# One matmul per token block for transposed rows and gate logits, and the expert counts in five wider matmuls

## The chip, the cores and the metric

The kernel runs as one program on one core of a Trainium2 chip. The metric is the device time of one execution in microseconds (us). Its engines are TensorE (PE for matmuls, PEld for loading a matmul's stationary operand), VectorE (DVE), ScalarE (ACT), GpSimd (POOL) and SyncE (SP, which issues DMAs here); each runs its own instruction list in order, and they wait for one another through semaphores.

## The reference, cut to what matters

Three layers follow one another on 4 sequences of 3072 tokens with 256 channels: a two-dimensional Fourier transform of which the real part is kept, a channel mix with squared ReLU and a sigmoid gate, and a mixture of experts (8 experts, capacity 384 tokens each).

```python
x = np.fft.fft(np.fft.fft(x, axis=1), axis=2).real          # _attn_ref
xk = mu_k * x + (1 - mu_k) * x_prev; xr = mu_r * x + (1 - mu_r) * x_prev
x3 = sigmoid(xr @ w_r) * (np.maximum(xk @ w_k, 0) ** 2 @ w_v)   # _moe_ref
logits = x3 @ w_gate                                        # _moe2_ref, N = 12288 tokens
expert_idx = np.argmax(logits, axis=1)
probs = softmax(logits - max)                               # gate_w = probs of the chosen expert
for i in range(N):                                          # in token order
    e = expert_idx[i]
    if counts[e] < capacity: disp[e, counts[e]] = x3[i]; pos[i] = counts[e]; counts[e] += 1
y = einsum(relu(einsum(disp, w1)), w2)
out[i] = gate_w[i] * y[expert_idx[i], pos[i]]               # kept tokens; the others stay zero
```

A token's slot is its rank among the tokens of its expert, so routing needs, for each token, its logits, the row of x3 and a running count. Once all 8 experts are full, later tokens change nothing.

## The kernel before

Phase 1 walks over tiles of 512 tokens (NTILE = 24). A tile n computes the hidden layer in 8 pieces `up(n, f)` (6 matmuls of 512 columns each; pieces 0 and 1 together as `first_ups`, L1079 and L1082), the gate `gate_in(n, h)` (6 matmuls for each half h), and 8 `down(n, f)` (12 matmuls each). ACT takes the ReLU (L612), DVE squares it (L843), ACT and DVE split the square into a high and a low part (L607, L838), since each fp32 product is made of three reduced-precision (fp32r) products in `product` (L287). The last four tiles of a sequence also carry the Fourier transform of the next one: `step1` (L970), `step2` (L983), `step3` (L995). They are called PAIRING, STEP1, STEP2 and STEP3 in the code.

x3 comes out as channels on partitions and tokens along the free axis. Routing tile n - 1 is done inside `before(n)`. PE, after `first_ups(n)`: `route_logits` (4 blocks of 128 tokens x 2 channel halves: the block of x3 stationary, 8 columns of `wg` moving, L1035), `route_rows` (8 transposes of 128x128 through the unit matrix into `tb`, three banks for four blocks, L1044), `gate_in(n, 0)`, `route_counts`, `gate_in(n, 1)`, `up(n, 2)`, `up(n, 3)`, `up(n, 4)`. `route_counts` (L1053, L1056) multiplies the one-hot table by a strictly lower triangle of ones (`earlier`) and by all ones (`ones`), 10 matmuls for the prefix inside the tile and 4 for the total. ACT copies the transposed rows out of PSUM (L601). DVE runs two chains of tiny dependent steps, each waiting for the one before: `route_choose` (maximum, difference, one-hot: L796 to L804) when the logits are there, and `route_place` (slot numbers, running base, "all full" flag: L818 to L829) when the counts are there. POOL then scatters the rows, with logits and token number behind them, into the DRAM table `dispatched` by indirect DMA (L498).

From tile 6 on every engine waits, after `before(n)`, for the flag of tile n - 1 (`walk`, L362) and leaves the loop when all experts are full; here 14 tiles are routed, and the fifteenth stops after its `before`. Phase 2 loads the rows of each expert (`got`, L408), turns them with PE transposes (L1366), and runs the two expert layers.

Nothing plans the order: it is the order in which each engine's block is written. The setup loads go through SP's queue: first x and the Fourier constants, then `load_weights` (L419 to L422, the last of them `wg`), `load_constants` (L412 to L415), the blanking of `dispatched` (L429), and `place_edge` (L398), which waits for ACT.

Of the kernel before, what the change touches and what calls it, by code (L numbers as in the profile page):

```python
# [18 lines left out]
P = 128  # L19
BATCH, SEQ, DIM, FF = 4, 3072, 256, 1024  # L20
EXPERTS, EFF = 8, 1024
# [16 lines left out]
DH = DIM // P  # L38
# [6 lines left out]
CHANNELS = list(range(P)) + [P] + list(range(DIM - 1, P, -1))  # L45
META = EXPERTS + 1
ROW = DIM + META
C3_COLS = 2 * SCOLS + 2 * SPECIAL
# [51 lines left out]
def build(nc, ins, out, cap):  # L100
# [26 lines left out]
    warm = sb("warm", [P, 3])  # L127

    got = sb("got", [P, 2, SP, ROW])

    with ExitStack() as before_up0_low:
# [15 lines left out]
    wr = ph("wr", [P, 2, DH, DIM], fp32r)  # L147
    wg = ph("wg", [P, DH, EXPERTS])
    mu_k = ph("mu_k", [P, DH])
# [8 lines left out]
    odd_copy = ph("odd_copy", [P, QUAD * SCOLS + N2])  # L158
    y = ph("y", [P, 2, SG, ROWS2])
    later_partner = y[:, :, :, :].rearrange("p o q r -> p (o q r)")[:, 0:FOLDED * DIM].rearrange("p (a d) -> p a d", a=FOLDED)  # L160
# [36 lines left out]

    tb = [banks[6], vb[0], vb[1]]
    lb = banks[7]
    lg = lb[:, 0:GRP * EXPERTS]  # L200
    prefix = lb[:, 64:64 + GRP * EXPERTS]
    total = lb[:, 128:128 + EXPERTS]

# [4 lines left out]
    wv_in = sem("wv_in")  # L208
    wg_in = sem("wg_in")
    third_in = sem("third_in")  # L210
# [51 lines left out]
    x3_done = sem("x3_done")  # L262
    lg_full = sem("lg_full")
    tr_full = sem("tr_full")
    row_copied = sem("row_copied")
# [13 lines left out]
    WV_HALVES = [slice(0, FT // 2), slice(FT // 2, FT)]  # L279
    ROUTE_STEPS = 14  # L280

# [99 lines left out]
    with ctx, phase1:  # L381
        block1 = nc.Block("phase1", no_gpsimd_drain=True)
        with block1 as block:

            @block.sync
            def _(sp):
# [78 lines left out]
            def _(pool):  # L465
# [3 lines left out]
                nc.gpsimd.memset(full[:, 0:2], 0).then_inc(routed, 2)  # L469
                pool.sem_inc(rows_free, 1)  # L470
                pool.wait_ge(consts_in, 16 * CONSTS)
                nc.gpsimd.tensor_copy(earlier[:, :], small[:, 0:P])
# [42 lines left out]
            def _(act):  # L515
# [177 lines left out]
            def _(dve):  # L693
# [88 lines left out]
                def route_choose(m):  # L782

                    k = [0]

                    def step(ins):
                        k[0] += 1
                        ins.then_inc(route_step, 1)
                        dve.wait_ge(route_step, m * ROUTE_STEPS + k[0] + 1)

                    logits = lg.rearrange("p (g e) -> p g e", e=EXPERTS)
                    shifted = rows[:, :, DIM:DIM + EXPERTS]
# [4 lines left out]
                    step(nc.vector.tensor_tensor(shifted, logits, top[:, :].unsqueeze(2).to_broadcast([P, GRP, EXPERTS]), ALU.subtract))  # L797
# [3 lines left out]
                    nc.vector.tensor_tensor(onehot[:, :, :], score[:, :, :], toprank[:, :].unsqueeze(2).to_broadcast([P, GRP, EXPERTS]),  # L801
                                            ALU.is_equal).then_inc(onehot_ready, 1)
                    step(nc.vector.tensor_copy(rows[:, :, ROW - 1], token[:, :]))
                    nc.vector.tensor_scalar(token[:, :], token[:, :], float(TOK), None, ALU.add).then_inc(route_step, 1)  # L804

                def route_place(m):

                    k = [6]

                    def step(ins):  # L810
# [12 lines left out]
                                                        over[:, :, :], ALU.mult, ALU.add))  # L823
                    step(nc.vector.tensor_tensor(pos[:, :, :], pos[:, :, :], onehot[:, :, :], ALU.mult))
                    step(nc.vector.tensor_reduce(slot_f[:, :], pos[:, :, :], AX.X, ALU.add))
# [129 lines left out]
            def _(pe):  # L955
# [52 lines left out]
                def first_dft():  # L1008
# [16 lines left out]
                    pe.wait_ge(tables, 1)  # L1025
                    pe.wait_ge(wg_in, 16)
# [12 lines left out]
                def route_rows(m):  # L1039
                    for g in range(GRP):  # L1040
                        if g == 3:
                            pe.wait_ge(row_copied, CREDIT + m * GRP + 1)
                        for h in range(DH):
                            done = nc.tensor.transpose(tb[g % 3][:, h * P:(h + 1) * P],  # L1044
                                                       x3[:, h, g * P:(g + 1) * P], ident)
                        done.then_inc(tr_full, 1)

                def route_counts(m):

                    pe.wait_ge(onehot_ready, m + 1)  # L1050
                    for g in range(GRP):
                        for before in range(g + 1):
                            mm(prefix[:, g * EXPERTS:(g + 1) * EXPERTS], (earlier if before == g else ones)[:, :],  # L1053
                               onehot[:, before, :], start=before == 0, stop=before == g)
                    for g in range(GRP):
                        done = mm(total, ones[:, :], onehot[:, g, :], start=g == 0, stop=g == GRP - 1)  # L1056
                    done.then_inc(counts_full, 1)

                def route(m):
                    route_logits(m)  # L1060
                    route_rows(m)
                    route_counts(m)
# [46 lines left out]
                def before(n):  # L1109
                    seq, stage = n // TILES + 1, stage_of(n)  # L1110
                    first_ups(n)
                    if n > 0:
                        route_logits(n - 1)
# [77 lines left out]
        he = sb("he", [P, 2, FT, cap], fp32r)  # L1191
        ye = sb("ye", [P, 2, SP, DIM])
        prob = sb("prob", [P, 2, SP, EXPERTS])
# [34 lines left out]
        with nc.Block("phase2") as block:  # L1228
# [26 lines left out]
            def _(act):  # L1255
# [13 lines left out]
                with act.Fori(0, EXPERTS // 2) as pair:  # L1269
                    for i in range(2):  # L1270
# [4 lines left out]
                        act.wait_ge(rows_in[i], 16 * (pair + 1))  # L1275
                        nc.scalar.activation(prob[:, i, :, :], got[:, i, :, DIM:DIM + EXPERTS], ACT.Exp).then_inc(prob_ready, 1)
                        for f in range(FT):
# [80 lines left out]
            def _(pe):  # L1358
                def turn(e, i, pair):

                    pe.wait_ge(rows_in[i], 16 * (pair + 1))
                    for h in range(DH):
                        if not isinstance(e, int):
                            pe.wait_ge(xe_ready, (e - 1) * DH + h + 1)
                        for j in range(SP):
                            done = nc.tensor.transpose(tbe[h][:, j * P:(j + 1) * P], got[:, i, j, h * P:(h + 1) * P], ident)  # L1366
                        done.then_inc(te_full, 1)
# [55 lines left out]
```

## Time and profile before

| | us |
|---|---|
| median of 3 runs | 660.05 (658.86 to 662.99) |
| profiled execution | 662.49 |
| its span | 659.2 |
| PE busy in it | 636.4 (97%) |
| DVE busy | 447.8 (68%) |
| ACT busy | 322.3 (49%) |
| POOL busy | 109.2 (17%) |
| mean granted TensorE clock | 0.989 |

The span is from the first to the last instruction of the profiled execution; 3.3 us of its time lie outside it. Busy shares are averages over two phases and several kinds of tiles. A matmul's own duration (start to modelled end) is longer than the distance from one to the next, because they are pipelined; what a stretch costs is read from the starts of its pieces in the chain that ended last.

### The profile page before, as it was taken

To read this page: it belongs to the slowest core of one execution; us is meant where nothing else is said; L and a number is where in the kernel's file an instruction comes from. 1 tells how busy PE (TensorE), PEld (TensorE's weight loads), DVE (VectorE), ACT (ScalarE), POOL (GpSimd) and SP (SyncE) were. 2 spreads that over 40 slices of the span, in tenths; PEclk is the share of its full clock that TensorE was granted. 3 is DMA by queue.
4 is the path that set the end of the run, shared out by engine and by line. 5 is a ranking of instruction groups with operands and counts; after the bars stand their busy time and mean duration, and the time that the engine had idled before them with its cause. 6 is when DMAs were issued, how large, how long until landed. Compare 5 with 4: busy or idle time off the path is not lost.

```text
span 659.2 us, 11078 instructions
## 1 busy us (share of the span) xinstructions
PE 636.4 (97%) x3708; PEld 544.6 (83%) x3708; DVE 447.8 (68%) x1004; ACT 322.3 (49%) x673; POOL 109.2 (17%) x104
## 2 busy tenths in 40 slices
PE   8989999999999999999999999999994999999996
PEld 5958888888888878888888888878883999999996
DVE  4468687977676577777877666587762766666771
ACT  1566445444535645535444435663543655555550
POOL 0520202020202001202020202020205111111111
PEclk9999999999999989999999999999998999999998
DMA  8936244231410014000000000032003654555000
GB/s 326 257 101 256 80 145 176 97 129 64 154 48 21 1 51 158 12 4 9 1 9 0 7 1 3 1 123 73 3 0 96 240 177 176 176 176 176 24 24 24
DMA packets 39295, 59.30 MB, mean 90 GB/s; under 512 B 4151, under 2 KB 30856, under 8 KB 39245
## 3 DMA queue, kind: packets, MB, share of 16 engines
q1 hardware_dynamic: 35404, 52.26, 24.1%
q0 software_dynamic: 3840, 6.42, 2.7%
q8 instruction: 25, 0.41, 0.3%
q14 instruction: 26, 0.20, 0.1%
HBM read 36.40 MB, written 26.58 MB: 96 GB/s over the span
## 4 chain that ended last, share of the span: by engine, by line
PE 88%; DVE 4%; ACT 4%; issue 2%; DMA 1%; POOL 0%; POOLq 0%; ACTq 0%; DVEq 0%
PE bank L287 65%; PE bank L1079 3%; PE bank L1035 3%; PE bank L983 3%; PE bank L970 3%; PE bank L995 3%; PE bank L344 2%; PE bank L1082 2%; PE bank L1044 2%; ACT xt L561 1%; PE bank L1366 1%; ACT rows L601 1%; DVE xk_raw L745 1%; DVE square L843 1%; DMA got<-dispatched 1%
## 5 line engine op out<-in xcount | busy, mean ns | idle before, releaser
L287 PE MATMUL bank<-k,wv 128*128 128x512 f32 x672 | 166.5, 398 | 0.0
L287 PEld LDWEIGHTS bank<-k,wv 128*128 128x128 f32 x672 | 125.7, 188 | 29.7
L287 PE MATMUL bank<-xk,wk 128*128 128x512 f32 x522 | 131.8, 399 | 0.0
L498 POOL DMA_INDIRECT dispatched<-rows,slot x56 | 64.7, 1156 | 400.0 <-DVE slot L826 387.2
L612 ACT ACTIVATE relu<-bank 128x512 f32<-128x512 f32 x116 | 67.7, 597 | 120.3 <-PE bank L287 68.3
L843 DVE TENSOR_TENSOR square<-relu 128x512 f32<-128x512 f32 x116 | 78.8, 690 | 67.4 <-ACT relu L612 60.8
L287 PEld LDWEIGHTS bank<-xk,wk 128*128 128x128 f32 x522 | 97.1, 188 | 22.5
L838 DVE TENSOR_TENSOR k<-square,k 128x512 fp32r<-128x512 f32 x115 | 78.9, 686 | 4.8 <-ACT k L607 4.8
L607 ACT ACTIVATE k<-square 128x512 fp32r<-128x512 f32 x115 | 72.0, 626 | 12.9 <-DVE square L843 12.9
L287 PE MATMUL bank<-down_w,he 128*128 128x256 f32 x576 | 70.9, 284 | 0.0
L287 PEld LDWEIGHTS bank<-down_w,he 128*128 128x128 f32 x576 | 69.6, 192 | 0.0
L1279 ACT ACTIVATE he<-bank 128x384 fp32r<-128x384 f32 x64 | 31.5, 492 | 61.6 <-PE bank L287 61.6
L1323 DVE SCALAR_TENSOR_TENSOR he<-bank,he 128x384 fp32r<-128x384 f32 x64 | 35.7, 557 | 30.1 <-ACT he L1279 30.1
L287 PE MATMUL bank<-xr,wr 128*128 128x512 f32 x180 | 50.2, 416 | 1.1 <-DVE xr L751 1.1
L1349 POOL DMA_INDIRECT out_rows<-ye,who x24 | 23.7, 986 | 118.7 <-DVE ye L1331 116.3
L287 PEld LDWEIGHTS bank<-xr,wr 128*128 128x128 f32 x180 | 32.5, 193 | 7.1 <-DVE xr L751 1.5
L1079 PE MATMUL bank<-xk,wk 128*128 128x512 f32 x120 | 33.4, 400 | 0.6 <-ACT xk L595 0.6
L287 PE MATMUL bank<-xe,up 128*128 128x384 f32 x192 | 34.0, 334 | 0.0
L630 ACT ACTIVATE gate_r<-bank 128x512 f32<-128x512 f32 x30 | 17.8, 597 | 32.7 <-PE bank L287 32.7
L287 PEld LDWEIGHTS bank<-xe,up 128*128 128x128 f32 x192 | 33.2, 188 | 0.0
L287 PE MATMUL bank<-xe,up_high 128*128 128x384 f32 x128 | 32.8, 337 | 0.0
L595 ACT ACTIVATE xr<-xr_raw 128x512 fp32r<-128x512 f32 x30 | 19.0, 633 | 25.8 <-DVE xr_raw L745 25.3
(117 smaller groups left out, 832.4 us busy)
## 6 DMA issues: line engine op xcount, KB each, us to landing
out_rows<-blank SPq DMA_DIRECT2D x16, 768.0 KB, 4.0
raw_up<-in_moe_w SPq DMA_DIRECT2D x8, 1024.0 KB, 5.2
raw_down<-in_moe_w SPq DMA_DIRECT2D x8, 1024.0 KB, 8.8
x_area<-in_x SPq DMA_DIRECT2D x12, 512.0 KB, 6.0
dispatched<-blank SPq DMA_DIRECT2D x1, 3180.0 KB, 20.9
got<-dispatched SPq DMA_DIRECT2D x8, 397.5 KB, 6.8
y<-in_x SPq DMA_DIRECT2D x6, 512.0 KB, 7.7
first_partner<-in_x SPq DMA_DIRECT2D x2, 512.0 KB, 7.7
```

Source lines behind the costliest of these rows:

```text
L287: done = nc.tensor.matmul(bank, w, x, start=first and i == 0, stop=last and i == len(terms) - 1)
L498: nc.gpsimd.indirect_dma_start(out=slots_dram, out_offset=bass.IndirectOffsetOnAxis(ap=slot[:, g:g + 1], axis=0), in_=rows[:, g, :], in_of ...
L607: nc.scalar.activation(k2_at(0, f), square[:, f % 2, :], ACT.Copy).then_inc(k2_high, 1)
L612: nc.scalar.activation(relu[:, f % 2, :], hb[f % 2][:, :], ACT.Relu).then_inc(hb_drained, 1)
L838: nc.vector.tensor_tensor(k2_at(1, f), square[:, f % 2, :], k2_at(0, f).bitcast(fp32), ALU.subtract).then_inc(squared, 1)
L843: nc.vector.tensor_tensor(square[:, f % 2, :], relu[:, f % 2, :], relu[:, f % 2, :], ALU.mult).then_inc(square_ready, 1)
L970: done = mm(bank[:, (a - lo) * P:(a - lo + 1) * P], x_own[:, a, channels], c_first[:, a, :], start=True, stop=True)
L983: done = mm(bank[:, (q - lo) * ZO:(q - lo + 1) * ZO], y[:, o, q, :], c_second[:, cols], start=True, stop=True)
L1079: mm(hb[f][:, :], wk[:, part, h, cut], xk[:, 0, h, :], start=h + part == 0, stop=False)
L1279: nc.scalar.activation(he[:, 0, f, :], hbe[f % 3][:, 0:cap], ACT.Relu).then_inc(he_high, 1)
L1323: nc.vector.scalar_tensor_tensor(he[:, 1, f, :], hbe[f % 3][:, 0:cap], 0.0, he[:, 0, f, :].bitcast(fp32), ALU.max, ALU.subtract).then_inc( ...
L1349: nc.gpsimd.indirect_dma_start(out=out, out_offset=bass.IndirectOffsetOnAxis(ap=who[:, i, j:j + 1], axis=0), in_=ye[:, i, j, :], in_offset ...
```

## The change

The gate weights are placed beside a unit matrix in one table `fan` of 136 columns: for channel half 0 `[unit, w_gate half 0]`, for half 1 `[w_gate half 1, unit]`. One fp32 matmul per token block and half, with the block of x3 stationary and `fan` moving, gives 128 transposed channels and that half's share of 8 logits. Rows are now 273 wide: 128 channels, logits of half 0, logits of half 1, 128 channels, token number. ACT copies 272 columns; DVE adds the two logit shares from the copied rows as a new first step. Each of the four blocks has its own bank, the fourth the one that also holds the counts. The one-hot table stands inside a padded one with 4 blocks of zeros before it and 1 behind it, so that 5 matmuls of 40 columns (the first with `earlier`, four with `ones` on ever later windows) accumulate all four prefixes and the total. `route_counts` moves behind `gate_in(n, 1)`. `fan` is filled by 4 DMAs where `wg` took 1. `y` now lies over `got` and `ye` (never live together).

```diff
-META = EXPERTS + 1
-ROW = DIM + META
+SPLIT = P + EXPERTS
+ROW = 2 * SPLIT + 1
...
-    onehot = ph("onehot", [P, GRP, EXPERTS], bf16)
+    padded = ph("padded", [P, 2 * GRP + 1, EXPERTS], bf16)
+    onehot = padded[:, GRP:2 * GRP, :]
+    logit = ph("logit", [P, GRP, EXPERTS])
...
-    tb = [banks[6], vb[0], vb[1]]
     lb = banks[7]
+    tb = [banks[6], vb[0], vb[1], lb]
+    counts = lb[:, 2 * SPLIT:2 * SPLIT + (GRP + 1) * EXPERTS]
...
-                    sp.dma_start(wg[:, :, :], ins["moe2_w_gate"].rearrange("(h p) e -> p h e", p=P)).then_inc(wg_in, 16)
+                    for h, lo in ((0, 0), (1, EXPERTS)):
+                        sp.dma_start(fan[:, h, lo:lo + P], ins["c_small"][:, 2 * P:3 * P]).then_inc(fan_in, 16)
+                    for h, lo in ((0, P), (1, 0)):
+                        sp.dma_start(fan[:, h, lo:lo + EXPERTS], ins["moe2_w_gate"][h * P:(h + 1) * P, :]).then_inc(fan_in, 16)
...
-                        act.wait_ge(tr_full, m * GRP + g + 1)
-                        nc.scalar.activation(rows[:, g, 0:DIM], tb[g % 3][:, 0:DIM], ACT.Copy).then_inc(row_copied, 1)
+                        act.wait_ge(rows_full, m * GRP + g + 1)
+                        nc.scalar.activation(rows[:, g, 0:2 * SPLIT], tb[g][:, 0:2 * SPLIT], ACT.Copy).then_inc(row_copied, 1)
...
-                    dve.wait_ge(lg_full, m + 1)
+                    dve.wait_ge(row_copied, CREDIT + GRP * (m + 1))
...
-                    step(nc.vector.tensor_reduce(top[:, :], logits, AX.X, ALU.max))
+                    step(nc.vector.tensor_tensor(logit[:, :, :], shifted, rows[:, :, SPLIT:SPLIT + EXPERTS], ALU.add))
+                    step(nc.vector.tensor_reduce(top[:, :], logit[:, :, :], AX.X, ALU.max))
...
-                def route_logits(m):
+                def route_rows(m):
                     pe.wait_ge(x3_done, DH * (m + 2))
                     for g in range(GRP):
+                        if tb[g] is lb:
+                            pe.wait_ge(routed, m + 2)
                         for h in range(DH):
-                            done = mm(lg[:, g * EXPERTS:(g + 1) * EXPERTS], x3[:, h, g * P:(g + 1) * P], wg[:, h, :],
-                                      start=h == 0, stop=h == DH - 1)
-                    done.then_inc(lg_full, 1)
-
-                def route_rows(m):
-                    for g in range(GRP):
-                        if g == 3:
-                            pe.wait_ge(row_copied, CREDIT + m * GRP + 1)
-                        for h in range(DH):
-                            done = nc.tensor.transpose(tb[g % 3][:, h * P:(h + 1) * P],
-                                                       x3[:, h, g * P:(g + 1) * P], ident)
-                        done.then_inc(tr_full, 1)
+                            done = mm(tb[g][:, h * SPLIT:(h + 1) * SPLIT], x3[:, h, g * P:(g + 1) * P], fan[:, h, :], start=True, stop=True)
+                        done.then_inc(rows_full, 1)
...
                     pe.wait_ge(onehot_ready, m + 1)
-                    for g in range(GRP):
-                        for before in range(g + 1):
-                            mm(prefix[:, g * EXPERTS:(g + 1) * EXPERTS], (earlier if before == g else ones)[:, :],
-                               onehot[:, before, :], start=before == 0, stop=before == g)
-                    for g in range(GRP):
-                        done = mm(total, ones[:, :], onehot[:, g, :], start=g == 0, stop=g == GRP - 1)
+                    for back in range(GRP + 1):
+                        done = mm(counts, (ones if back else earlier)[:, :], padded[:, GRP - back:2 * GRP + 1 - back, :].rearrange("p g e -> p (g e)"),
+                                  start=back == 0, stop=back == GRP)
                     done.then_inc(counts_full, 1)
...
                     gate_in(n, 0)
+                    gate_in(n, 1)
                     if n > 0:
                         route_counts(n - 1)
-                    gate_in(n, 1)
```

On PE, inside `before(1)` (all 14 routed tiles read alike), the list was this before, from the logits (`wg`) over the transposes (moving operand `small`, the unit matrix) and the first half of the gate (`xr,wr`) to the counts and the second half:

```order
L1035 MATMUL bank<-wg,x 128x8 [waits x3_done]
L1035 MATMUL bank<-wg,x 128x8 x7
L1044 MATMUL bank<-small,x 128x128 x6
L1044 MATMUL bank<-small,x 128x128 [waits row_copied]
L1044 MATMUL bank<-small,x 128x128
L287 MATMUL bank<-xr,wr 128x512 [waits gated,mixed]
L287 MATMUL bank<-xr,wr 128x512 x5
L1053 MATMUL bank<-onehot,earlier 128x8 [waits onehot_ready]
...
L1056 MATMUL bank<-onehot,ones 128x8 x4
L287 MATMUL bank<-xr,wr 128x512 x6
```

and is this in the changed kernel:

```order
L1045 MATMUL bank<-fan,x 128x136 [waits x3_done]
L1045 MATMUL bank<-fan,x 128x136 x5
L1045 MATMUL bank<-fan,x 128x136 [waits routed]
L1045 MATMUL bank<-fan,x 128x136
L291 MATMUL bank<-xr,wr 128x512 [waits gated,mixed]
L291 MATMUL bank<-xr,wr 128x512 x11
L1052 MATMUL bank<-padded,earlier 128x40 [waits onehot_ready]
L1052 MATMUL bank<-padded,ones 128x40 x4
```

Eight matmuls and eight transposes became eight matmuls, the wait for a row copy in their midst is gone, and 12 gate matmuls instead of 6 stand ahead of the wait for the one-hot table.

On DVE, at the same place, the chain that makes the one-hot table was this before, behind the last low part of the previous piece:

```order
L838 TENSOR_TENSOR k<-square,k 128x512 [waits k2_high,square_ready]
L796 TENSOR_REDUCE top<-bank 128x4 [waits route_step,rows_free,lg_full]
L797 TENSOR_TENSOR rows<-bank,top 128x4x8 [waits route_step]
L798 SCALAR_TENSOR_TENSOR score<-rows,small 128x32 [waits route_step]
L800 TENSOR_REDUCE toprank<-score 128x4 [waits route_step]
L801 TENSOR_TENSOR onehot<-score,toprank 128x32 [waits route_step]
```

and is this now:

```order
L846 TENSOR_TENSOR k<-square,k 128x512 [waits k2_high,square_ready]
L803 TENSOR_TENSOR logit<-rows 128x32 [waits route_step,rows_free,row_copied]
L804 TENSOR_REDUCE top<-logit 128x4 [waits route_step]
L805 TENSOR_TENSOR rows<-logit,top 128x4x8 [waits route_step]
L806 SCALAR_TENSOR_TENSOR score<-rows,small 128x32 [waits route_step]
L808 TENSOR_REDUCE toprank<-score 128x4 [waits route_step]
L809 TENSOR_TENSOR padded<-score,toprank 128x32 [waits route_step]
```

The chain has one step more, and it starts on ACT's fourth row copy (`row_copied`) instead of on PE's logits (`lg_full`).

## Rows read from the trace of the kernel before

**Rows 1.** The page: busy time, granted clock in 40 slices, chain by line.
```profile
PE 636.4 (97%) x3708; PEld 544.6 (83%) x3708; DVE 447.8 (68%) x1004; ACT 322.3 (49%) x673; POOL 109.2 (17%) x104
...
PEclk9999999999999989999999999999998999999998
...
PE 88%; DVE 4%; ACT 4%; issue 2%; DMA 1%; POOL 0%; POOLq 0%; ACTq 0%; DVEq 0%
```

**Rows 2.** Chain that ended last, third tile: start us, us, what.
```profile
99.82 1.68 PE bank L1035 x16
101.50 0.28 PE bank L1044 x2
...
101.87 0.39 ACT rows L601
102.26 0.04 issue
102.31 0.44 PE bank L1044 x2
102.74 1.39 PE bank L287 x6
104.14 0.25 PE bank L1053 x10
104.38 0.10 PE bank L1056 x4
```

**Rows 3.** The same chain: other fp32 matmuls, first of each kind.
```profile
138.88 1.78 PE bank L970 x16
173.31 1.32 PE bank L983 x12
206.20 1.78 PE bank L995 x16
```

**Rows 4.** Timeline of the last expert: start us, us, engine, line, operation.
```profile
626.99 8.70 PEld L287 LDWEIGHTS bank<-down_w,he 128*128 128x128 f32 x72
...
635.62 8.29 PEld L287 LDWEIGHTS bank<-xe,up 128*128 128x128 f32 x48
```

**Rows 5.** Timeline of ACT, DVE and PE in the third tile's routing.
```profile
99.62 1.09 ACT L612 ACTIVATE relu<-bank 128x512 f32<-128x512 f32 x2 [5.03 <-PE bank L1082]
100.98 0.63 ACT L607 ACTIVATE k<-square 128x512 fp32r<-128x512 f32 x1 [0.27 <-DVE square L843]
101.87 1.30 ACT L601 ACTIVATE rows<-bank 128x256 f32<-128x256 f32 x4 [0.26 <-PE bank L1044]
102.32 0.18 DVE L796 TENSOR_REDUCE top<-bank 128x4 f32<-128x32 f32 x1
102.54 0.19 DVE L797 TENSOR_TENSOR rows<-bank,top 128x32 f32<-128x32 f32 x1
103.21 0.19 DVE L801 TENSOR_TENSOR onehot<-score,toprank 128x32 bf16<-128x32 f32 x1
104.52 0.19 DVE L818 TENSOR_TENSOR pos<-bank,base 128x32 f32<-128x32 f32 x1 [0.83 <-PE bank L1056]
106.33 0.15 DVE L829 TENSOR_SCALAR full<-least 128x1 int32<-128x1 f32 x1
108.06 0.69 DVE L843 TENSOR_TENSOR square<-relu 128x512 f32<-128x512 f32 x1 [1.58 <-ACT relu L612]
```

**Rows 6.** Chain through a STEP3 tile and out of it.
```profile
210.78 0.88 PE bank L995 x8
212.07 0.60 ACT relu L612
```

**Rows 7.** Stretches: us, busy of PE, PEld, DVE, ACT, POOL, granted clock, DMA share, GB/s.
```profile
99.82:128.49 28.67, 28.57 (x149) 23.20 (x148) 24.33 (x50) 14.38 (x28) 4.68 (x4) 1.00 0.37 130
236.79:266.99 30.20, 30.20 (x149) 24.66 (x149) 21.92 (x47) 13.48 (x26) 4.67 (x4) 0.94 0.34 114
239.00:240.00 1.00, 1.00 (x8) 0.90 (x6) 0.83 (x3) 0.96 (x4) 0.00 (x0) 0.50 0.61 234
```

**Rows 8.** Chain at the end of phase 1.
```profile
489.71 1.68 PE bank L1035 x16
...
495.76 0.18 DVE slot L826
...
501.22 3.58 DMA dispatched<-rows,slot
504.87 4.06 DMA got<-dispatched
```

**Rows 9.** Timeline of the start: SP's issues, and who takes the data.
```profile
9.86 5.23 SPq L422 DMA_DIRECT2D wg<-in_moe_w_gate  x1
17.57 0.68 SPq L429 DMA_DIRECT2D dispatched<-blank  x1
24.50 5.05 POOL L477 TENSOR_TENSOR wk<-raw_wk,wk 128x512 fp32r<-128x512 f32 x4 [0.96 <-ACT wk L571]
37.09 0.92 SPq L398 DMA_DIRECT2D xt<-edge  x1
39.71 0.40 ACT L561 ACTIVATE xt<-xt 1x252 f32<-1x252 f32 x1
```

**Rows 10.** Stretches of the start, columns as in rows 7.
```profile
34.00:36.00 2.00, 2.00 (x14) 1.52 (x14) 1.28 (x4) 1.41 (x5) 2.00 (x2) 1.00 0.96 174
36.00:37.00 1.00, 1.00 (x4) 0.49 (x3) 0.29 (x1) 1.00 (x3) 1.00 (x1) 1.00 0.15 34
```

More of the change, by code:

```diff
@@ L127, in build @@
     warm = sb("warm", [P, 3])
+    with ExitStack() as before_got:
+        y = sb("y", [P, 2, SG, ROWS2], fp32, before_got)
     got = sb("got", [P, 2, SP, ROW])
+    ye = sb("ye", [P, 2, SP, DIM])
+    sb("y_end", [P, 2 * SG * ROWS2 - 2 * SP * (ROW + DIM)])
     with ExitStack() as before_up0_low:
@@ L147, in build @@
     wr = ph("wr", [P, 2, DH, DIM], fp32r)
-    wg = ph("wg", [P, DH, EXPERTS])
+    fan = ph("fan", [P, DH, SPLIT])
     mu_k = ph("mu_k", [P, DH])
@@ L158, in build @@
     odd_copy = ph("odd_copy", [P, QUAD * SCOLS + N2])
-    y = ph("y", [P, 2, SG, ROWS2])
     later_partner = y[:, :, :, :].rearrange("p o q r -> p (o q r)")[:, 0:FOLDED * DIM].rearrange("p (a d) -> p a d", a=FOLDED)
@@ L196, in build @@
     rb = banks[4:6]
-    tb = [banks[6], vb[0], vb[1]]
     lb = banks[7]
-    lg = lb[:, 0:GRP * EXPERTS]
-    prefix = lb[:, 64:64 + GRP * EXPERTS]
-    total = lb[:, 128:128 + EXPERTS]
+    tb = [banks[6], vb[0], vb[1], lb]
+    counts = lb[:, 2 * SPLIT:2 * SPLIT + (GRP + 1) * EXPERTS]
+    prefix = counts[:, 0:GRP * EXPERTS]
+    total = counts[:, GRP * EXPERTS:]
     second_in = sem("second_in")
@@ L208, in build @@
     wv_in = sem("wv_in")
-    wg_in = sem("wg_in")
+    fan_in = sem("fan_in")
     third_in = sem("third_in")
@@ L262, in build @@
     x3_done = sem("x3_done")
-    lg_full = sem("lg_full")
-    tr_full = sem("tr_full")
+    rows_full = sem("rows_full")
     row_copied = sem("row_copied")
@@ L279, in build @@
     WV_HALVES = [slice(0, FT // 2), slice(FT // 2, FT)]
-    ROUTE_STEPS = 14
+    ROUTE_STEPS = 15
     def product(pe, bank, operands, first=True, last=True):
@@ L470, in _ @@
                 pool.sem_inc(rows_free, 1)
+                nc.gpsimd.memset(padded[:, :, :], 0.0)
                 pool.wait_ge(consts_in, 16 * CONSTS)
@@ L789, in step @@
                         dve.wait_ge(route_step, m * ROUTE_STEPS + k[0] + 1)
-                    logits = lg.rearrange("p (g e) -> p g e", e=EXPERTS)
-                    shifted = rows[:, :, DIM:DIM + EXPERTS]
-                    dve.wait_ge(lg_full, m + 1)
+                    shifted = rows[:, :, P:SPLIT]
+                    dve.wait_ge(row_copied, CREDIT + GRP * (m + 1))
                     dve.wait_ge(rows_free, m + 1)
                     dve.wait_ge(route_step, m * ROUTE_STEPS + 1)
-                    step(nc.vector.tensor_reduce(top[:, :], logits, AX.X, ALU.max))
-                    step(nc.vector.tensor_tensor(shifted, logits, top[:, :].unsqueeze(2).to_broadcast([P, GRP, EXPERTS]), ALU.subtract))
+                    step(nc.vector.tensor_tensor(logit[:, :, :], shifted, rows[:, :, SPLIT:SPLIT + EXPERTS], ALU.add))
+                    step(nc.vector.tensor_reduce(top[:, :], logit[:, :, :], AX.X, ALU.max))
+                    step(nc.vector.tensor_tensor(shifted, logit[:, :, :], top[:, :].unsqueeze(2).to_broadcast([P, GRP, EXPERTS]), ALU.subtract))
                     step(nc.vector.scalar_tensor_tensor(score[:, :, :], shifted, 0.0, rank.unsqueeze(1).to_broadcast([P, GRP, EXPERTS]),
@@ L800, in route_choose @@
                     step(nc.vector.tensor_reduce(toprank[:, :], score[:, :, :], AX.X, ALU.max))
-                    nc.vector.tensor_tensor(onehot[:, :, :], score[:, :, :], toprank[:, :].unsqueeze(2).to_broadcast([P, GRP, EXPERTS]),
+                    nc.vector.tensor_tensor(onehot, score[:, :, :], toprank[:, :].unsqueeze(2).to_broadcast([P, GRP, EXPERTS]),
                                             ALU.is_equal).then_inc(onehot_ready, 1)
@@ L806, in route_place @@
                 def route_place(m):
-                    k = [6]
+                    k = [7]
                     def step(ins):
@@ L823, in route_place @@
                                                         over[:, :, :], ALU.mult, ALU.add))
-                    step(nc.vector.tensor_tensor(pos[:, :, :], pos[:, :, :], onehot[:, :, :], ALU.mult))
+                    step(nc.vector.tensor_tensor(pos[:, :, :], pos[:, :, :], onehot, ALU.mult))
                     step(nc.vector.tensor_reduce(slot_f[:, :], pos[:, :, :], AX.X, ALU.add))
@@ L1025, in first_dft @@
                     pe.wait_ge(tables, 1)
-                    pe.wait_ge(wg_in, 16)
+                    pe.wait_ge(fan_in, 16 * 2 * DH)
                     pe.wait_ge(wk_split, len(WK_PIECES))
@@ L1112, in before @@
                     if n > 0:
-                        route_logits(n - 1)
                         route_rows(n - 1)
@@ L1191, in build @@
         he = sb("he", [P, 2, FT, cap], fp32r)
-        ye = sb("ye", [P, 2, SP, DIM])
         prob = sb("prob", [P, 2, SP, EXPERTS])
@@ L1275, in _ @@
                         act.wait_ge(rows_in[i], 16 * (pair + 1))
-                        nc.scalar.activation(prob[:, i, :, :], got[:, i, :, DIM:DIM + EXPERTS], ACT.Exp).then_inc(prob_ready, 1)
+                        nc.scalar.activation(prob[:, i, :, :], got[:, i, :, P:SPLIT], ACT.Exp).then_inc(prob_ready, 1)
                         for f in range(FT):
@@ L1365, in turn @@
                         for j in range(SP):
-                            done = nc.tensor.transpose(tbe[h][:, j * P:(j + 1) * P], got[:, i, j, h * P:(h + 1) * P], ident)
+                            done = nc.tensor.transpose(tbe[h][:, j * P:(j + 1) * P], got[:, i, j, h * (SPLIT + EXPERTS):h * (SPLIT + EXPERTS) + P], ident)
                         done.then_inc(te_full, 1)
```

1 line of the change is left out of this document (removed).

## The prediction

> **What bounds the kernel now.** I read the page first: PE is busy for 97% of the span, and 88% of the chain that ended last is PE [rows 1]. So a microsecond taken out of PE's list is a microsecond of the end, as long as what PE then waits for comes earlier too. Next I read the chain through one plain tile (the third, from 99.82 us) for what routing costs on PE, as distances between the starts of its pieces. The logits take 1.68 us for 8 matmuls, each recorded twice, so 0.105 us a record [rows 2]. The transposes run from 101.50 to 102.74, 1.24 us, and 0.34 us of that is a stall: PE waits until ACT has copied the first block (0.39 us) out of a bank that the fourth block needs [rows 2]. The counts take 104.14 to 104.48, 0.34 us for 14 small matmuls [rows 2]. Together PE spends 2.92 + 0.34 = 3.26 us a tile on routing, on the path, in 14 tiles.
>
> Then the timeline of ACT and DVE at the same place [rows 5]: both have gaps there, so the question is only whether they deliver the one-hot table before PE asks for it.
>
> **The new row matmuls.** Per tile 8 fp32 matmuls, stationary 128x128, 136 columns moving. The trace has close relatives: `step1` with 128 columns, 16 records in 1.78 us, 0.111 a record; `step2` with 129 columns, 12 in 1.32, 0.110; `step3` with 96 or 120 columns, 16 in 1.78, 0.111 [rows 3]. With 8 columns it is 0.105 [rows 2]. That the price hardly moves from 8 to 129 columns says that up to there the loading of the stationary block sets it. Each record of an fp32 matmul streams its columns twice (two records of 0.111 for 128 columns fit four streams at 2.4 GHz: 4 x 128 / 2.4 = 213 ns of 222), so 136 columns stream for 0.113 us a record, just above the load.
> - Lower bound: 0.111, the 128-column row.
> - Upper bound: 0.127. The down matmuls of phase 2 stream 256 columns once, at (635.62 - 626.99) / 72 = 0.120 us [rows 4]; scaled by 272/256 that is 0.127.
> - Taken: 0.111 x 136/128 = 0.118, since the 128-column row is the same kind of matmul. 16 records: 1.89 us (1.78 to 2.03).
>
> So the stretch of 2.92 us becomes 1.89: **1.03 us less a tile**. The stall of 0.34 is inside that sum; with four banks for four blocks nothing waits there. The new wait for `routed` before the fourth block asks for the flag of the tile before, which was written 22 us earlier (it comes about 6.5 us after a tile's rows start [rows 5]).
>
> The Trainium skill, in "FP8 and Floating Point Precision", says that a true fp32 product takes four passes through the array; by that rule alone 136 columns would be 4 x 136 / 2.4 = 227 ns a matmul and 1.81 us a tile, an estimate. The rows with 128 columns bear the four passes out and lie 4% above it.
>
> **The counts.** 14 matmuls of 8 columns in 0.34 us are 0.024 us each [rows 2]. 40 columns stream for 0.017 us, less than that. Lower bound 5 x 0.024 = 0.12; upper bound, if loading and streaming add up, 5 x 0.041 = 0.21. Taken: 0.13, **0.21 us less**. Both together 1.24 us a tile.
>
> **The new wait.** The one-hot table now hangs on ACT's fourth copy. With T the start of the rows (99.82): ACT's high part k ends at T + 1.79, and the first copy then waited 0.26 for PE [rows 5]. Now block 0 is there at T + 0.47, so the copies follow ACT's own work at about T + 1.71 (neighbours on ACT overlap by some 0.1). Four copies of 256 columns took 1.30, with 0.385 for one, so 0.305 apart; 16 more columns add at most 0.013 each. They end at T + 1.71 + 3 x 0.318 + 0.40 = T + 3.06. DVE's steps are 0.222 apart (102.32 to 102.54) and the one-hot step takes 0.19 [rows 5]: add, maximum, difference, score, rank, one-hot end at T + 3.10 + 5 x 0.222 + 0.19 = T + 4.40. Before, it was ready at 103.40, T + 3.58, so it comes 0.82 us later.
> PE gets there at T + 1.89 + 2 x 1.40 = T + 4.69, because both gate halves (1.39 each [rows 2]) now stand ahead. Slack 0.25 us after a 0.04 signal: no stall, but little cover. In the old order, with one half ahead, PE would have waited 1.1 us.
> Behind it: counts end at T + 4.82 (before T + 4.66), and DVE's `route_place` with the flag, from 104.52 to 106.48 before, ends at T + 6.8. DVE's next work, the square of piece 2, waited 1.58 us for ACT's ReLU and began at T + 8.24 [rows 5]; PE's pieces behind the counts come 1.24 earlier, so it can begin at T + 7.0. DVE is free 0.2 us before that. Likewise the flag that PE needs to go on after `up(n, 4)` is there at T + 6.8, and PE reaches it at T + 4.82 + 3 x 1.40 = T + 9.0.
>
> **Where PE is not the path.** In a STEP3 tile (two of them) PE hands over to ACT and DVE at 210.78 + 0.88, and up to there PE alone is the chain [rows 6]. ACT was released by that very matmul and not by its own backlog, and its and DVE's work before it hangs on the same PE pieces, so these tiles keep the 1.24 too; I take off 0.15 in all for the thin slack.
>
> **The last routed tile.** There the path is not PE but the slot numbers: `slot` at 495.76 with T = 489.71, and then scatter and reload [rows 8]. By the times above slots are ready 0.16 later after T than before. So 13 tiles give and the 14th takes. Rows of 1092 instead of 1060 bytes add 3% to the scatter (3.58) and to the first reload (4.06) where data moves: at most 0.2, taken 0.1.
>
> **The start.** `fan` needs 4 DMAs for 1, with 128 KB of unit matrices, and the blanking grows by 96 KB. SP already sat 5.23 us on `wg` [rows 9]. The DMA engines are full until about 36.2 us, at some 174 to 205 GB/s [rows 10], so 224 KB push their end by 1.1 us to about 37.3. The first to feel it is the edge row, issued at 37.09 and needed at 39.71 [rows 9]. That is covered. The constants are needed by POOL, which had to wait 0.96 for ACT anyway [rows 9]. Cost 0; without cover, up to 1.
>
> **Sum.** 13 x 1.24 = 16.1; less 0.16, 0.15 and 0.1: 15.7 us. Against the profiled execution's 662.49 that is 646.8. That execution lies 2.4 above the median of the three runs, 660.05, so for a median I forecast 660.05 - 15.7, rounded: **644.5 us**. The price bounds alone give 13 x 0.18 = 2.3 either way (1.78 or 2.03 for the rows, 0.12 or 0.21 for the counts): 643 to 647.5. The three runs themselves spread by 4 us.
>
> **Rivals.**
> *The one-hot table comes late.* If the four copies do not overlap (4 x 0.40) and ACT or DVE is half a microsecond later than I place it, PE stands at the counts in every tile. It decides once the table comes after T + 4.69; each 0.1 us beyond costs 1.3 us. Late by 0.3 to 0.7: 648.5 to 653.5. For it: slack of only 0.25 out of a sum of ten terms. Against: the copies did overlap. 15%.
>
> *The clock does not fall.* After the first STEP3 tile the granted clock was 0.50 (1.2 GHz instead of 2.4) from about 239 to 242 us, while transposes ran after PE had waited 0.93 us for x3, and that tile took 30.20 us where a plain one takes 28.67 [rows 7]. If the fall does not come, because the transposes are gone, another 1.5 us go: 643. Against: all other tiles ran the same transposes at 1.00, and the idle time before them stays. 20%.
> The Trainium skill, "TensorE: Matmul & The Clock Gate", part 4, says that transposes do not count as activity for the clock; by that rule the change helps here. This trace agrees in one tile and contradicts it in the others, where nothing was idle before.
>
> *The start slips.* If the extra DMAs hold SP as `wg` did (5.23 more), the blanking ends near 41 and the edge row behind it; 2 to 3 us come back: 647. 4%.
>
> *Slower: load and stream of the wider matmul do not overlap.* 136 columns stream just longer than the stationary load, and in fp32 both go in two parts. If each record paid for both, 0.105 + 0.113 = 0.218, the rows would cost 3.49 us a tile: 0.57 more than before, less 0.21 for the counts, 13 times: 664.7. It decides at 3.13 / 16 = 0.196 a record. Against: 129 columns at 0.110 show the overlap. 4%. With other mishaps that eat the whole gain, 5% for slower.
>
> *The change does not shorten PE's list as it says*, because what went was hidden: excluded for most of it, since the pieces stand in the chain end to end [rows 2]. 2%.
>
> **Numbers.** The forecast proper (643 to 647.5) has 54%, the clock case 20% at 643, late table 15%, start 4%, no gain 2%, slower 5%. The range 641 to 650.5 takes in the price bounds, the clock case with the runs' spread below, and the milder half of the late table above; about 2 in 10 lie outside. A difference under 1% (6.6 us) is about what a measurement of this kernel cannot tell from none. Faster by over 1% (below 653.4): 0.92; within 1%: 0.04; slower by over 1%: 0.04.
>
> **What would show it.** In the chain of a plain tile: the `fan` matmuls as 16 records in 1.78 to 2.03 us with no ACT piece in between; then 12 gate matmuls in 2.8; 5 counts matmuls in 0.12 to 0.21, with no DVE step ahead of them. From T to T of plain tiles: 27.4 us instead of 28.67. DVE's first routing step near T + 3.1. Wrong if a `padded` step of DVE stands in the chain in every tile, if a `fan` record is above 0.13, if 39 to 46 us shows a wait for the edge row, or if DVE's later squares release PE.

## The result and the profile after

| | before | after |
|---|---|---|
| median | 661.52 us (4 runs) | 641.59 us (4 runs, 641.32 to 641.90) |
| profiled execution | 662.49 | 641.74 |
| its span | 659.2 | 639.9 |
| distance from plain tile to plain tile | 28.67 | 27.36 |

The ratio is 0.9689 (95% interval 0.9626 to 0.9753), 19.9 us less in the medians. Run again beside 19 runs of the kernel before (median 662.55), the changed kernel had 642.35, ratio 0.9692 (0.9651 to 0.9734). So faster, as forecast; the time lies at the lower end of the stated range, and the gain is 20 us, not 15.7. Set against the 660.05 that the forecast started from, the ratio means 639.5, below the range.

The chain that ended last, third tile (start us, us, what), answers to [rows 2]:

```profile
97.83 1.85 PE bank L1045 x16
99.69 2.80 PE bank L291 x12
102.49 0.14 PE bank L1052 x5
...
125.19 1.85 PE bank L1045 x16
```

The reader is to see four pieces end to end with nothing of ACT or DVE between them: 1.85 us where logits, transposes and stall took 2.92, and 0.14 where the counts took 0.34; from 97.83 to 125.19 is one tile, 27.36 us.

The timeline of the other engines at the same place answers to [rows 5]:

```profile
99.00 0.63 ACT L615 ACTIVATE k<-square 128x512 fp32r<-128x512 f32 x1 [0.27 <-DVE square L851]
99.53 1.25 ACT L609 ACTIVATE rows<-bank 128x272 f32<-128x272 f32 x4
100.81 0.19 DVE L803 TENSOR_TENSOR logit<-rows 128x32 f32<-128x32 f32 x1 [0.39 <-ACT rows L609]
101.93 0.19 DVE L809 TENSOR_TENSOR padded<-score,toprank 128x32 bf16<-128x32 f32 x1
102.66 0.19 DVE L826 TENSOR_TENSOR pos<-bank,base 128x32 f32<-128x32 f32 x1 [0.25 <-PE bank L1052]
104.79 0.69 DVE L851 TENSOR_TENSOR square<-relu 128x512 f32<-128x512 f32 x1 [0.17 <-ACT relu L620]
```

With T = 97.83, the first routing step of DVE begins at T + 2.98, the one-hot table ends at T + 4.29, and PE is at the counts at T + 4.66. DVE's wait for the next ReLU has shrunk from 1.58 to 0.17 us, and it still waits: it is not late.

The granted clock in the stretches behind the two STEP3 tiles (columns as in rows 7), the first of which had 0.50 in [rows 7]:

```profile
229.00:233.00 4.00, 3.39 (x23) 3.11 (x24) 3.66 (x6) 2.60 (x8) 0.00 (x0) 1.00 0.61 201
233.00:237.00 4.00, 3.97 (x22) 2.94 (x21) 3.08 (x18) 1.97 (x5) 0.00 (x0) 1.00 0.00 0
417.00:421.00 4.00, 3.98 (x23) 3.09 (x21) 3.27 (x11) 2.38 (x6) 0.00 (x0) 1.00 0.55 180
```

Where the difference of the two profiled executions lies, by the start of the first hidden pieces of each tile in the two timelines: the first of them comes 0.7 us earlier (68.2 and 67.5); 13 tiles take 400.8 us for 418.6, 17.75 less; the rest, 0.9 less; and 1.4 us lie outside the span. A second trace of the changed kernel (`after_again`) has the same 400.8 for the 13 tiles, but its first piece comes at 68.7 and its rest takes 172.4 us, as in the kernel before (172.5), so nothing shows that the 0.7 and the 0.9 come from the change. Of the 13 tiles, eleven give 1.28 to 1.32 each, the tile behind the first STEP3 tile 2.38 (28.86 for 31.24), and the one behind the second 1.08.

### The profile page after: what moved, and what is told of

It is laid out like the page before. It is cut to its first block, busy times and chain, and to the rows that moved or that the text cites. A ratio compares the mean times of both kernels' runs of the same rounds, so it can differ in the third digit from the quotient of the medians.

```text
span 639.9 us, 10620 instructions
## 1 busy us (share of the span) xinstructions
PE 618.6 (97%) x3470; PEld 530.1 (83%) x3470; DVE 452.6 (71%) x1018; ACT 320.2 (50%) x673; POOL 108.6 (17%) x105
## 4 chain that ended last, share of the span: by engine, by line
PE 88%; DVE 5%; ACT 3%; issue 2%; DMA 1%; POOL 0%; POOLq 0%; DVEq 0%; ACTq 0%
PE bank L291 66%; PE bank L1045 4%; PE bank L1075 4%; PE bank L991 3%; PE bank L978 3%; PE bank L1003 2%; PE bank L348 2%; PE bank L1078 2%; ACT xt L569 1%; PE bank L1360 1%; DVE square L851 1%; DVE xk_raw L753 1%; ACT xk L603 1%; ACT xt L559 1%; DVE xt L742 1%
## 5 line engine op out<-in xcount | busy, mean ns | idle before, releaser
L291 PE MATMUL bank<-xr,wr 128*128 128x512 f32 x180 | 45.9, 403 | 1.1 <-DVE xr L759 1.1
L865 DVE TENSOR_TENSOR x<-gate_r,bank 128x512 f32<-128x512 f32 x28 | 19.0, 686 | 18.3 <-PE bank L291 18.2
```

The lines of the kernel that those rows point to most:

```text
L291: done = nc.tensor.matmul(bank, w, x, start=first and i == 0, stop=last and i == len(terms) - 1)
```

## The experiments

**The two parts apart.** `rows_only`:

```diff
-                    for back in range(GRP + 1):
-                        done = mm(counts, (ones if back else earlier)[:, :], padded[:, GRP - back:2 * GRP + 1 - back, :]...
+                    for g in range(GRP):
+                        for before in range(g + 1):
+                            mm(prefix[...], (earlier if before == g else ones)[:, :], onehot[:, before, :], start=before == 0, stop=before == g)
+                    ... (and the 4 matmuls of the total, as before)
```

> The changed kernel with the old 14 small counts matmuls put back; everything else as changed. If the two parts add and PE is the path, the counts stretch is 0.34 us again, a plain tile 27.57 us instead of 27.36, and the median 2.7 us above the changed kernel: about 644.3. Rival: the counts are hidden behind something in the new order (or the wider counts matmuls had a hidden cost), then it is within 1 us of the changed kernel.

Measured 645.32 us, ratio to the kernel before 0.9746 (0.9727 to 0.9765), plain tile 27.59.

`counts_only` is the reverse edit of the kernel before: the padded table and the loop over `back`, logits and transposes as they were.

> The kernel before with only the counts changed: padded one-hot table, 5 matmuls of 40 columns, in the old place between the gate halves. If the parts add: 0.21 us a tile, 2.7 us below the kernel before (658.8 against 661.5), a plain tile 28.46 us. Rival: the new matmuls are not the cheap part and nothing moves.

Measured 658.61, ratio 0.9944 (0.9924 to 0.9964), plain tile 28.44. Its chain (start us, us, what):

```profile
100.29 1.68 PE bank L1038 x16
101.97 0.28 PE bank L1047 x2
...
103.22 1.40 PE bank L289 x6
104.62 0.14 PE bank L1055 x5
```

The 5 wide matmuls take 0.14 us in the old place too. The parts add: 0.9746 x 0.9944 = 0.9691, and 0.23 us a tile in either direction for the counts. The rival of each is refuted. `counts_only` still has the fall of the clock (1.00 behind the first STEP3 tile, 0.64 from 432 to 436 us behind the second) and `rows_only` has none, and neither has `old_order`, so it is the edit of the rows that took it away. The median of `counts_only` lies 4.5 us below that of the kernel before beside it (663.13), where 13 tiles give 3.0; both have the fall in some runs and not in others.

**The order.** `old_order`:

```diff
                     gate_in(n, 0)
-                    gate_in(n, 1)
                     if n > 0:
                         route_counts(n - 1)
+                    gate_in(n, 1)
```

> The changed kernel with the counts back between the two gate halves. The one-hot table is ready 4.3 us after the rows start, and PE would now stand at the counts 3.25 us after it. Theory (the late one-hot table is real and the moved gate half is its cover): PE waits about 1.1 us in every tile, plain tile 28.4 us, 13 x 1.1 = 14 us slower, 655 to 657. Rival (the move was not needed, the table comes early enough or later work gives the wait back): within 2 us of 641.6.

Measured 660.05, ratio 0.9955 (0.9936 to 0.9974): 18 us slower than the changed kernel, plain tile 28.61. Its timeline, and its chain behind it:

```profile
103.95 0.19 PE L1052 MATMUL bank<-padded,earlier 128*128 128x40 bf16 x1 [1.07 <-DVE padded L809]
```
```profile
103.70 0.20 DVE padded L809
103.91 0.05 issue
103.95 0.29 PE bank L1052 x5
```

PE stands 1.07 us before the counts, and the 5 matmuls then take 0.29 instead of 0.14. In the changed kernel their first weight load runs while the last gate matmul is still draining (PE's gate row ends at 102.49):

```profile
102.32 0.10 PEld L1052 LDWEIGHTS bank<-padded,earlier 128*128 128x128 bf16 x1 [0.27 <-DVE padded L809]
```

Behind a wait, nothing in front of them is left to overlap with. Together that is 1.25 us a tile, 16.3 in 13 tiles; the expected 655 to 657 was missed by 3 us, of which this explains 2 and the scatter of start and end can be the rest. In tiles, the change without its one line on the order gains 0.06 us each (28.61 for 28.67).

**How thin the cover is.** `more_steps1` and `more_steps3` add one or three copies to DVE's chain:

```diff
                     step(nc.vector.tensor_tensor(logit[:, :, :], shifted, rows[:, :, SPLIT:SPLIT + EXPERTS], ALU.add))
+                    step(nc.vector.tensor_copy(score[:, :, :], logit[:, :, :]))     # once, or three times
```

> The changed kernel with one more dependent DVE step (a copy, 0.22 us) in the chain that makes the one-hot table. The trace of the changed kernel has the table at 4.3 us after the rows start and PE at the counts at 4.66, slack about 0.35. Theory: the step is covered on PE and costs only the 0.2 us of the last tile, 641.8, no difference. Rival: the chain is already on the path somewhere, then +0.22 x 13 = 2.9 us.

Measured 643.12, ratio 0.9694 (0.9657 to 0.9731), plain tile 27.43: 0.07 more.

> The same with three more steps, 0.67 us. Theory: slack of 0.35 is used up, PE waits 0.32 us in 13 tiles and the last tile pays 0.67: +4.8 us, 646.4. If the chain had ample cover as before the change: +0.7 only. If every step were on the path: +8.7.

Measured 650.31, ratio 0.9798 (0.9761 to 0.9834), plain tile 27.87: 0.51 more. In its chain ACT and DVE now stand in front of the counts:

```profile
103.89 0.20 DVE padded L812
104.09 0.04 issue
104.14 0.29 PE bank L1055 x5
```

The two agree: 0.22 - 0.07 and 0.67 - 0.51 leave a cover of 0.15 to 0.16 us. The start times had said 0.37 (4.66 - 4.29). What lies between is the overlap shown above: PE takes up the counts at 102.32, not at 102.49, and the table ends at 102.12, which after the signal of 0.04 leaves 0.16. So the medians came out above the theory's 641.8 and 646.4. That three steps cost 8.7 us, the figure of "every step on the path", is chance: 13 x 0.51 = 6.6, the last tile 0.67, and the rest, 1.4, is about what start and end scatter by.

**The price of the row matmuls.** `double_rows` issues each twice:

```diff
-                        for h in range(DH):
+                        for h in (0, 1, 0, 1):
                             done = mm(tb[g][:, h * SPLIT:(h + 1) * SPLIT], x3[:, h, g * P:(g + 1) * P], fan[:, h, :], start=True, stop=True)
```

> The changed kernel with every row matmul issued twice into the same place (the second overwrites the first): 16 more fp32 matmuls of 136 columns a tile, in 14 tiles. If they are on the path at the price read from the changed kernel (16 records in 1.85 us): +1.85 us in 13 tiles, 24 us, 665.6. If the late one-hot table's slack absorbs part: less. The granted clock should show no fall behind the STEP3 tiles, since only 136-column matmuls are added.

Measured 667.64, ratio 1.0068 (1.0043 to 1.0092), plain tile 29.21, exactly 1.85 more. It is 26 us and not 24, as it would be if the last tile pays as well, whose slots also wait for the rows (14 x 1.85 = 25.9).

**Who lets the clock fall.** Four kernels. `plain_mm` is the kernel before without transposes:

```diff
-                            done = nc.tensor.transpose(tb[g % 3][:, h * P:(h + 1) * P],
-                                                       x3[:, h, g * P:(g + 1) * P], ident)
+                            done = mm(tb[g % 3][:, h * P:(h + 1) * P], x3[:, h, g * P:(g + 1) * P], ident, start=True, stop=True)
```

> The kernel before with its 8 transposes a tile written as plain fp32 matmuls against the same unit matrix. Cost by the rows of 128 columns: 16 records x 0.111 = 1.78 us for 0.90 of transposes plus 0.34 of stall, which should go since ACT is early enough then: +0.54 us a tile, 13 times, +7 us, 668. If it is the transposes that let the granted clock fall behind the first STEP3 tile, that tile shows 1.00 throughout; if it is the idle time before them, the clock falls here too.

Measured 670.76, ratio 1.0130 (1.0112 to 1.0148), plain tile 29.32 (0.65 more; the 16 records take 1.89 us). The clock fell all the same:

```profile
244.00:248.00 4.00, 4.00 (x27) 3.30 (x27) 1.14 (x7) 1.21 (x4) 0.00 (x0) 0.63 0.02 5
```

`short_first` puts matmuls as short as the old logits in front of the new rows:

```diff
                     for g in range(GRP):
+                        for h in range(DH):
+                            mm(tb[0][:, 0:EXPERTS], x3[:, h, g * P:(g + 1) * P], fan[:, 0, P:SPLIT], start=True, stop=True)
+                    for g in range(GRP):
                         if tb[g] is lb:
```

> The changed kernel with 8 matmuls of 8 columns a tile (as the old logits) put in front of the row matmuls, results overwritten. Cost 1.68 us x 13 = 22 us, 663.5. It tells what lets the granted clock fall behind the STEP3 tiles in phase 1: if it is the old short logits matmuls after the idle time (the transposes were cleared by the kernel with plain matmuls, which still fell), the fall comes back at 240 to 245 us or at 440 us in the trace, with mean clocks of 0.985 to 0.989 in the timed runs; if it is something else, the clock stays at 1.00 there and 0.990 in the mean, as in the kernel with doubled row matmuls.

Measured 668.91, ratio 1.0076 (1.0052 to 1.0100), plain tile 29.15, 1.79 more: 1.69 in the short matmuls themselves and 0.11 in the rows behind them, which now take 1.96. That makes 14 x 1.79 = 25 us without a fall, not the 22 expected. The fall is back behind both STEP3 tiles, and four of the seven runs have a mean clock of 0.985 (669.3 to 669.5 us, but one 668.9), the other three 0.990 (667.2 to 667.6):

```profile
240.00:244.00 4.00, 4.00 (x22) 4.00 (x22) 1.61 (x3) 1.85 (x5) 0.00 (x0) 0.60 0.33 123
...
436.00:440.00 4.00, 3.48 (x22) 3.00 (x22) 3.84 (x7) 2.20 (x4) 0.00 (x0) 0.85 0.52 156
```

`double_rows`, which adds as much work in matmuls of 136 columns, has 1.00 there and 0.990 or more in all six runs. And `wide_logits` is the kernel before with 128 columns for its logits, transposes kept:

```diff
-    wg = ph("wg", [P, DH, EXPERTS])
+    wg = ph("wg", [P, DH, P])                    # columns 8 to 127 set to zero
...
-                            done = mm(lg[:, g * EXPERTS:(g + 1) * EXPERTS], x3[:, h, g * P:(g + 1) * P], wg[:, h, :],
+                            done = mm(lg[:, g * P:(g + 1) * P], x3[:, h, g * P:(g + 1) * P], wg[:, h, :],
```

> The kernel before with one edit: the logits matmuls take 128 columns (the 8 gate columns and 120 of zeros) instead of 8, transposes and counts as they were. By the price of plain fp32 matmuls of 128 columns (16 records in 1.89 us) a tile costs 0.2 us more: 28.88 us, 2.7 us in 13 tiles. If the short logits matmuls are what lets the granted clock fall behind the STEP3 tiles, the clock shows 1.00 there and every timed run has a mean of 0.989 to 0.992, and the median is then 0 to 1 us from the kernel before (2.7 lost, 2 to 4 won back). If the transposes or the idle time alone do it, the fall stays and the median is 2.7 us above it.

Measured 659.52, ratio 0.9961 (0.9941 to 0.9981), 3.0 us below the kernel before, with 0.990 to 0.992 in all ten runs:

```profile
236.00:240.00 4.00, 3.90 (x29) 3.48 (x30) 3.69 (x11) 2.13 (x6) 0.00 (x0) 1.00 0.59 193
240.00:244.00 4.00, 4.00 (x31) 3.12 (x30) 2.01 (x13) 1.39 (x3) 0.80 (x1) 1.00 0.00 0
```

The wait for x3 behind the first STEP3 tile is there as before:

```profile
235.86 2.05 PE L1036 MATMUL bank<-wg,x 128*128 128x128 f32 x16 [0.92 <-DVE x L858]
```

The same wait stands in the changed kernel (0.92) and in `double_rows` (0.92), which have no fall either, and in the kernel before (0.93), `plain_mm` (0.91) and `short_first` (0.92), which have one. Among these kernels the fall follows the 8-column matmuls behind that wait, not the transposes, and not the wait alone. It does not come each time: `plain_mm` and the kernel before have none behind the second STEP3 tile of their traces. Why short matmuls let the clock fall, no run here shows.

The price was forecast wrong: a plain tile takes 28.63 us, not 28.88 but 0.04 less than before. The wide logits take 1.78 for 1.68, and the first transposes behind them 0.23 for 0.28; part of what short matmuls cost stands in the piece behind them, here and in `short_first`. Matmuls with 120 columns of zeros cost nothing in a tile, and the kernel is faster without the fall.

**Rows wider, nothing else.** `wide_rows`:

```diff
-META = EXPERTS + 1
+META = EXPERTS + 9
```

> The kernel before with only its rows widened from 265 to 273 numbers (8 zeros more), as the change has them: 3% more in the blanking, the scatter and the reload. Theory: within 0.5 us of the kernel before, since only the last tile's scatter and the first reload are exposed. Rival: a wider row aligns or costs otherwise in the scatter or at the start, then over 1 us either way.

Measured 662.29, ratio 0.9983 (0.9958 to 1.0008): no difference.

**The changed kernel again.**

> The changed kernel once more, beside the kernel with a kept clock and other runs of the kernel before: 641.6, with no fall of the granted clock in phase 1, and 19 to 22 us below the kernel before, depending on how many of that one's runs have a fall (663 with, 660 without).

Measured 642.35, as told above.

**A kept clock at the change of phases.** `warm_tail`:

```diff
+                def last():
+                    route(NTILE - 1)
+                    pe.wait_ge(routed, NTILE + 2)
+
-                walk(pe, before, after, lambda: route(NTILE - 1))
+                walk(pe, before, after, last)
+                keep_warm_with(10, ident, small[:, 0:3 * P])
```

> The changed kernel with 10 matmuls of 384 columns against the unit matrix behind PE's last work of phase 1, results unused, so that PE stays busy while the last rows are scattered and read back. In the changed kernel the granted clock is 0.50 from about 483.7 to 493.5 us and the first turn, the four warming matmuls and the start of the first expert run at it; the stretch from the rows' arrival to the second expert took 13.4 us. If the clock holds, the 6 turning matmuls take 0.66 instead of 1.54, the warming ones 1.7 instead of 2.56 and the first expert pieces 0.3 less: 2 us, 639.6. If the 2 us of idle time that remain before the rows arrive let it fall all the same, or ACT and DVE set the pace there: 641.6, or up to 0.7 more because the phases change later.

Measured 644.30, ratio to the kernel before 0.9723 (0.9680 to 0.9766): 2 us slower than the changed kernel, though the mean clock rose to 0.996. Its timeline:

```profile
482.66 8.41 PE L348 MATMUL bank<-small 128*128 128x384 f32 x20 [2.08 <-issue]
...
491.49 0.85 PE L1365 MATMUL bank<-small,got 128*128 128x128 f32 x6 [0.42 <-PEq L387]
...
493.45 4.71 POOL L1339 TENSOR_TENSOR down_w<-raw_down,down_w 128x1024 fp32r<-128x1024 f32 x2
493.75 2.12 DVE L1305 TENSOR_SCALAR prob_sum<-prob_sum 128x3 f32<-128x3 f32 x1
495.99 2.20 DVE L1308 CAST who<-got 128x3 uint32<-128x3 f32 x1
498.71 0.61 PE L291 MATMUL bank<-xe,up_high 128*128 128x384 f32 x2 [1.50 <-DVE he L1322]
```

The warming ended at 491.1 and held the turn of the first rows, which begins at 488.87 in the changed kernel, until 491.49: ten matmuls took 8.4 us, nearly half of that at the lower clock (0.59 in the mean from 483 to 487 us). The turn itself took 0.85 instead of 1.54. A further 1.50 us went to a DVE that came late: its copy of the token numbers (L1308) took 2.20 us beside POOL's subtraction, 0.14 in the changed kernel, where it comes after that. My "up to 0.7 more" was a third of it. The changed kernel stays the best one run.

## Why the prediction was right and where it was not

**The sum of a tile held.** Rows forecast 1.89 (1.78 to 2.03), measured 1.85, 0.116 a record; the counts forecast 0.13, measured 0.14; T to T forecast 27.4, measured 27.36. `rows_only`, `counts_only` and `double_rows` confirm each price by itself. The gain of a plain tile was 1.31 and not 1.24: 0.04 of it is the row price, 0.03 the pieces between.

**The step that failed is the clock.** I took its fall for a feature of one tile of one run, priced it at 1.5 us, gave it 20%, and left it out of the sum. The kernel before has it in most executions: behind the first STEP3 tile in its own trace, behind both in that of `wide_rows`. Of its 19 runs beside `wide_logits`, the five with a mean clock of 0.990 have spans of 657.5 to 658.6 us, median 658.0; those with 0.983 to 0.985 have 660.8 to 663.1; the median of all 19 is 660.6. The four runs of the changed kernel beside them have 640.4 to 641.9, median 640.6. So of the 20.0 us between the spans, 17.4 are there when the clock does not fall, and 2.6 are the clock, which stood at nothing in the sum. With these 2.6 the forecast gain of 15.7 would have been 18.3.

The price of one fall was near: the tile behind the first STEP3 tile took 31.24 us before and 29.96 in `wide_logits`, 1.28 for the fall, and in `wide_rows` 32.69, 2.73 for a longer one. The 1.5 was the distance to a plain tile, of which 0.25 stays without a fall. What was not asked is how often it comes. The reason given for it was wrong too. I tied the fall to the transposes, and the Trainium skill ("TensorE: Matmul & The Clock Gate", part 4) would have it so, since it says that transposes do not count as activity; `plain_mm` falls without one, and `wide_logits` keeps the clock with all of them, so this kernel's runs speak against that reading. The spread of the first three times, 658.86 to 662.99, was the hint: the changed kernel, in which the fall is gone, repeats within 0.6 us (641.32 to 641.90) and within 1.4 the second time.

**What is left of the 20 us.** Eleven tiles at 1.30 and two at 1.09 make 16.5 us, where the forecast had 16.1 less 0.15. That leaves about 1 us of the 17.4 without a place; start and end vary by that much between traces of one kernel.

**The base and the range.** The forecast started from 660.05, the median of three runs, of a kernel whose median over 19 was 662.55. And its sum does not give its inner range: 644.5 with 2.3 either way is 642.2 to 646.8, not 643 to 647.5.

**The deductions.** The two STEP3 tiles gave 1.28 each, like the others, but the tiles behind them gave 1.10 (2.38 less the 1.28 of the fall) and 1.08, so 0.4 in all was lost there and not 0.15; no run here says by what. 0.1 for wider rows: no difference in `wide_rows`. 0.16 for the last tile: from its first hidden piece to the end it is 172.5 us before and 171.6 and 172.4 in two traces of the changed kernel, too scattered to tell. Start: the first hidden piece began at 67.2 to 68.9 us in the thirteen profiles beside that of the kernel before (68.2), 67.2 and 67.3 being kernels with the old load, so nothing is to be read from the 0.7.

**The late one-hot table.** Forecast T + 4.40 against T + 4.69, measured 4.29 against 4.66: this rival stayed out, but by less than the start times say. Cover measured 0.15 us. In `old_order` I said 1.1 us a tile and it was 1.25, by the same lost overlap.

**The slower rival** asked for 0.196 us a record; it was 0.116.

## What to carry to other kernels

When a kernel before scatters by several microseconds, look in its trace for stretches at the lower clock and put their price, times how often they come, into the sum: a change may remove them by accident. Replacing very short matmuls that follow a wait by wider ones can pay: up to 128 columns it cost nothing in a tile here. And when a chain on other engines grows behind a matmul block, move independent matmuls in front of the wait in the same edit: here that order was worth 18 of the 20 us, and its cover is 0.15 us.

## What the runs showed of the hardware that was not expected

- Sixteen records of fp32 matmuls with 8 columns took 1.68 us, and with 128 columns 1.78, but in phase 1 the granted clock fell to 0.50 only in kernels with the former, after PE had waited 0.5 or 0.9 us for x3.
- Fp32 matmuls behind the short ones took 0.11 us more for 16 records than without them: 1.89 with 128 columns (`plain_mm`) for 1.78, and 1.96 with 136 (`short_first`) for 1.85. So the short ones save nothing over 128 columns.
- Five small matmuls took 0.14 us without a wait in front and 0.29 behind one (`old_order`, `more_steps3`).
- A DVE step on 128x3 numbers that begins while POOL subtracts tiles of 128x1024 ended only when that subtraction ended: after 0.98 us in the kernel before (512.85 and 512.82), after 2.04 in the changed kernel (493.81 and 493.78). In `warm_tail` two such steps fell into it, 2.12 and 2.20 us, the second ending at 498.19 with POOL's at 498.16. A like step outside it took 0.14.
